# A recurrent state kernel with two gated layers: the state product moved to four 64-row by 64-column tiles, behind the state's update

## The chip, the cores and the metric

The kernel runs on one core of a Trainium2 chip. The metric is the device time of one execution in microseconds (us), taken as the median of three runs. TensorE (PE in the rows) does the matrix products, VectorE (DVE) and ScalarE (ACT) the elementwise work and the copies out of PSUM, GpSimd (POOL) elementwise work in SBUF, SyncE (SP) issues the transfers.

## The reference, cut to what matters

```python
# r, k, v, w: (4 batches, 8 heads, 768 steps, 48), u: (8, 48)
for t in range(S):
    cur = einsum('bhd,bhe->bhde', u * k[t], v[t])
    y[t] = einsum('bhd,bhde->bhe', r[t], state + cur)
    state = w[t][..., None] * state + einsum('bhd,bhe->bhde', k[t], v[t])
x = y as (3072 tokens, 384)
x = (sigmoid(x @ w_gate) * (x @ w_val)) @ w_out       # 384 -> 1536 -> 384
g = x @ w2_in                                          # 384 -> 2048
out = where(g > 0, g, exp(min(g, 0)) - 1) @ w2_out     # -> 384
```

## The kernel before, in words

The time axis is cut into six blocks of 128 steps. The four batches are cut into two halves of two, so attention runs in 12 rounds q, each one block of one half: 2 batches (b, or i) of 4 head pairs (p), 2 heads (e) in each pair, 16 heads of 48 channels in all. A round is a list of steps (STAGES, L48): transposes of w, r and k (Tw, Tr, Tk), six levels L1 to L6 of a triangular score matrix, the transpose back of the decayed k (KT), then the two steps this case is about. **Y** makes the output: for each head, V against the score matrix A (the score product, L617) plus the old state ST against the decayed r (RP) (the state product, L623), both accumulated in PSUM. **S** makes the state's growth, k against v (L631). Each step exists for b = 0 and b = 1. VectorE then adds the growth to the decayed state SW and writes ST (L951).

The score product uses all 128 rows of the array and 48 columns; head e = 0 writes PSUM partitions 0 to 47 and head e = 1 partitions 64 to 111, so the two heads stand in two column tiles. The state product has the same shape: ST holds head e on its own 64 rows and zeros on the others, and the moving RP of the pair carries both heads. One bank holds Y of one batch.

TensorE's program is one written order (PROGRAM): in it the attention steps are spread between the thirds of the first gated layer (L657 gate and value, L666 the layer's output), by the weights EVEN and SHORT. Set m = 0 is round 0, set 1 is round 1, both 256 tokens wide; from set 2 on a set is two rounds and 512 tokens wide. All engines walk the same list. The attention steps share three PSUM banks in turn (NBK, bank_of, bank_free): a step waits until the bank of three fills before it has been read. The two calls of S share one bank.

After Y, ScalarE copies the bank into xs (heads of pairs 0 to 2) and y3 (pair 3), both calls of Y in turn (L755 to L766), SyncE moves y3 into the free partitions of xs with six transfers (move_y, L375 on), ScalarE rounds xs to xh and VectorE takes the rest as xl (split_y), and then the set's first L657 can start. VectorE patches the diagonal of A with two masked copies per round (L941, in its KT steps); call b of Y waits for the copy of its batch (d_diag).

The weights of the first layer are split into high and low parts while round 0 and set 0 run (L993). After 640 us only the second layer is left (L682, L690).

In the compiled program of the kernel before, each of these fp32 products is two pairs of weight load and matmul, one behind the other and on the same tile; both pairs appear in the rows, so 192 products are x384.

Of the kernel before, what the change touches and what calls it, by code (L numbers as in the profile page):

```python
# [13 lines left out]
def build(nc, r, k, v, w, u, w_gate, w_val, w_out, w2_in, w2_out, out):  # L14
# [16 lines left out]
    B, H, S, D = r.shape  # L31
    P = 128
# [12 lines left out]
    assert 2 ** NL == P and HD == KC * P and D <= HP  # L45


    STAGES = ["Tw", "Tr", "Tk"] + [f"L{i}" for i in range(1, NL)] + ["KT", "Y", "S"]  # L48
    NBK = 3
    EVAC = 8  # L50
    PLACE = {"r": 0, "k": 1, "w": 2}
# [50 lines left out]
    for j in range(F1):  # L102
# [5 lines left out]
    EVEN = {**{(name, b): 1 for name in STAGES for b in range(U)},  # L108
            **{(name, b): 0.7 for name in STAGES[:3] for b in range(U)}, ("Tk", 1): 2.5,
            **{(f"L{li}", b): 2 * b for li in range(1, NL) for b in range(U)},  # L110
            ("KT", 1): 3, ("Y", 0): 0, ("Y", 1): 0, ("S", 0): 0, ("S", 1): 2}

    SHORT = {**{(name, b): x for name, x in (("Tw", 1.6), ("Tr", 1.6), ("Tk", 1.6), ("L1", 5), ("L2", 5), ("L3", 5), ("L4", 4),
                                             ("L5", 2.5), ("L6", 2.5)) for b in range(U)},
             **{(f"L{li}", b): 2 * x * b for li, x in ((1, 5), (2, 5), (3, 5), (4, 4), (5, 2.5), (6, 2.5)) for b in range(U)},
             ("Tk", 1): 4, ("KT", 0): 1, ("KT", 1): 4, ("Y", 0): 0, ("Y", 1): 0, ("S", 0): 0, ("S", 1): 2}

    def spread(dense, parts, room, share):

# [59 lines left out]
    with ctx:  # L179
# [145 lines left out]
        def _(sp):  # L325
# [23 lines left out]
            def load_v(q):  # L349
                n, hf = q // HALF, q % HALF  # L350
                if n > 0:

                    sp.wait_ge(s_att, count("a", q - HALF, "S", 1))
                for b in range(U):
                    dst = V[:, hf, b * PR:(b + 1) * PR, :, :].rearrange("p g e d -> p (g e) d")
                    sp.dma_start(dst, v[hf * U + b, :, n * P:(n + 1) * P, :].rearrange("h t d -> t h d")
                                 ).then_inc(v_loaded[hf], 16)
# [73 lines left out]
            for m in range(NS - 1):  # L431
                for q in range(2, NQ):
                    if phase["a", q, "Tk", 1] == m and q + 1 < NQ:
                        load_half(q + 1)
                        load_v(q + 1)
                        load_shift(q + 1)
                    if phase["a", q, "S", 1] == m:
                        move_y(q)
                store_x2(m)

# [104 lines left out]
        def _(pe):  # L545
# [20 lines left out]
            def attention(q, name, b):  # L566
                hf = q % HALF
                bank = ps[:, bank_of("a", q, name, b), :]
                pairs = range(b * PR, (b + 1) * PR)
                if name[0] == "T" or name == "KT":  # L570
                    if name == "KT":
                        pe.wait_ge(p_k, level(q, NL - 1, b))
                        src = K
                    else:
                        if b == 0 and q == 0:
                            pe.wait_ge(d_zero, STAGES.index(name) + 1)
                        if b == 0:
                            pe.wait_ge(nat_loaded[PLACE[name[1]]], 32 * (q + 1))
                        src = nat[:, PLACE[name[1]]]
                    bank_free("a", q, name, b)  # L580
                    for p, g in enumerate(pairs):
                        last = nc.tensor.transpose(bank[:, p * P:(p + 1) * P], src[:, g, :], ident[:])  # L582
                    last.then_inc(s_att, 1)
                elif name[0] == "L":
                    li = int(name[1:])
                    L = 2 ** li
                    pe.wait_ge(d_r, level(q, li - 1, b))
                    pe.wait_ge(p_k, level(q, li - 1, b))
                    bank_free("a", q, name, b)
                    if li < NL - 1:  # L590

                        C = COLS[li]
                        for g in pairs:
                            for c in range(P // C):
                                own = slice(c * C, (c + 1) * C)
                                Rb = R[:, :, g, own].rearrange("q e (i two l) -> q e i two l", two=2, l=L)
                                last = mm(bank[own, g * C:(g + 1) * C].rearrange("p (e i l) -> p e i l", e=2, l=L),  # L597
                                          K[:, g, own], Rb[:, :, :, 1, :], start=True, stop=True)
                    else:

                        for g in pairs:
                            for e in range(2):
                                last = mm(bank[e * L:(e + 1) * L, g * L:(g + 1) * L], K[:, g, 0:L], R[:, e, g, L:P],  # L603
                                          start=True, stop=True)
                    last.then_inc(s_att, 1)
                elif name == "Y":
                    pe.wait_ge(d_mask, masked(q, NM - 1))
                    if b == 0:
                        pe.wait_ge(a_score, (NL - NM) * (q + 1))
                        pe.wait_ge(v_loaded[hf], 32 * (q // HALF + 1))  # L610
                        wait(pe, d_s, 2 * (q - 1))
                    bank_free("a", q, name, b)

                    pe.wait_ge(d_diag, 2 * q + b + 1)
                    for p, g in enumerate(pairs):
                        for e in range(2):
                            mm(bank[e * HP:e * HP + D, p * P:(p + 1) * P], V[:, hf, g, e, :], A[:, g, e, :],  # L617
                               start=(p == 0), stop=False, skip_group_check=True)
                    pe.wait_ge(a_rp, 2 * q + b + 1)
                    pe.wait_ge(d_r, level(q, NL - 1, b))  # L620
                    for p, g in enumerate(pairs):
                        for e in range(2):
                            last = mm(bank[e * HP:e * HP + D, p * P:(p + 1) * P], ST[:, hf, g, e, :], RP[:, g, :],  # L623
                                      start=False, stop=True, skip_group_check=True)
                    last.then_inc(s_att, 1)
                else:
                    pe.wait_ge(a_evac, EVAC * q + 6 + b + 1)
                    bank_free("a", q, name, b)
                    for p, g in enumerate(pairs):
                        for e in range(2):  # L630
                            last = mm(bank[e * HP:e * HP + D, g * D:(g + 1) * D], KM[:, g, e * HP:e * HP + D],  # L631
                                      V[:, hf, g, e, :], start=True, stop=True)
                    last.then_inc(s_att, 1)
# [75 lines left out]
        def _(act):  # L709
# [3 lines left out]
            def attention(q, name, b):  # L713
# [38 lines left out]
                            last = copy(RP[rows, b * PR:(b + 1) * PR, 0:L], R[rows, e, b * PR:(b + 1) * PR, 0:L])  # L752
                        last.then_inc(a_rp, 1)

                elif name == "Y":  # L755
                    act.wait_ge(s_att, count("a", q, name, b))
                    if b == 0:
                        wait(act, xs_loaded, 16 * MOVES * q)
                    if b == 0 and q == 1:
                        act.wait_ge(d_wlo, NR1 + ONCE)  # L760
                    elif b == 0 and q >= HALF:
                        act.wait_ge(d_xlo, KC * (set_of(q - HALF) + 1))
                    bank = ps[:, bank_of("a", q, name, b), :].rearrange("p (c t) -> p c t", c=PR)
                    t = hf * TH + b * P
                    copy(xs[:, :, t:t + P], bank[:, 0:KC, :])
                    copy(y3[:, b, :], bank[:, KC, :]).then_inc(a_y, 1)  # L766

            def split_y(m):
                n, halves = SETS[m]
# [95 lines left out]
        def _(dve):  # L865
# [28 lines left out]
            def attention(q, name, b):  # L894
# [42 lines left out]
                elif name == "KT":  # L937
                    dve.wait_ge(a_score, (NL - NM) * (q + 1))
                    dve.wait_ge(d_near, 2 * (q + 1))
                    i = P // 2  # L940
                    nc.vector.copy_predicated(  # L941
                        A[:, pairs].rearrange("p g e (i j) -> p (g e) i j", j=2),
                        masks[:, 0, :].bitcast(I32).unsqueeze(1).unsqueeze(3).to_broadcast([P, 2 * PR, i, 2]),
                        near[:, 2 * b * PR:2 * (b + 1) * PR].unsqueeze(2).to_broadcast([P, 2 * PR, i, 2])).then_inc(d_diag, 1)
                elif name == "S" and b == 1:
                    dve.wait_ge(p_sw, 2 * (q + 1))
                    dve.wait_ge(s_att, count("a", q, name, b))
                    new = bank[:, 0:G * D].rearrange("p (g d) -> p g d", g=G)
                    for e in range(2):
                        rows = slice(e * HP, e * HP + D)  # L950
                        tt(ST[rows, hf, :, e, :], SW[rows], new[rows], ALU.add).then_inc(d_s, 1)  # L951
# [5 lines left out]
                if (q, name, b) == (0, "L4", 0):  # L957
                    sum_after(q)
                elif (q, name, b) == (0, "L4", 1) or (q > 0 and (name, b) == ("Tw", 1)):
                    sum_own(q)  # L960
                elif (name, b) == ("S", 1) and q + 1 < NQ:
                    sum_after(q + 1)

            def split_y(m):
# [104 lines left out]
```

## Time and profile before

| what | value |
|---|---|
| median of 3 runs | 1128.24 us (1127.53 to 1129.59) |
| profiled execution | 1124.52 us |
| its span, first to last instruction | 1122.8 us |
| TensorE busy | 1062.5 us, 95% |
| VectorE, ScalarE, GpSimd busy | 663.4, 482.6, 268.2 us |
| mean granted TensorE clock | 0.977 |
| the chain that ended last, by engine | TensorE 85%, VectorE 8% |

The profiled execution is 3.7 us below the median of the runs. A matmul's recorded length is modelled and longer than the time it keeps the engine, so the distance between starts is what to read.

### The profile page before, as it was taken

How to read it: one execution, taken by the hardware profiler on the slowest of the kernel's cores; microseconds unless marked ns; L12 is line 12 of the kernel's file. 1: busy time of each engine (PE TensorE's matmuls, PEld its weight loads, DVE VectorE, ACT ScalarE, POOL GpSimd, SP SyncE). 2: the span in 40 equal slices, each digit the busy share in tenths (PEclk: the TensorE clock that was granted, in tenths of full speed). 3: DMA queues.
4: the chain of work that ended last, by engine and by line, in shares of the span. 5: the costliest groups of instructions: out<-in, count | busy, mean ns of one | idle time of the engine just before them, and what ended most of it. 6: DMA issues, size and time to landing. Idle time of an engine off the chain costs nothing.

```text
span 1122.8 us, 19998 instructions
## 1 busy us (share of the span) xinstructions
PE 1062.5 (95%) x8124; PEld 921.1 (82%) x8124; DVE 663.4 (59%) x914; ACT 482.6 (43%) x895; POOL 268.2 (24%) x258
## 2 busy tenths in 40 slices
PE   4677789999999999999999999999999999999998
PEld 4576778878787888888787888799899999999998
DVE  6878687787948785876678433353434333343433
ACT  2535433534343344334343333464445454454543
POOL 8424162444615351624253100000000000000000
PEclk7699999999999999999999999999999999999999
DMA  7573504041213404050500051120101010010000
GB/s 142 81 134 86 96 2 68 20 65 31 39 46 51 67 2 81 17 68 5 92 5 1 5 155 57 46 82 1 57 2 57 1 43 14 1 57 1 29 1 29
DMA packets 146651, 51.44 MB, mean 46 GB/s; under 512 B 116352, under 2 KB 144256, under 8 KB 146560
## 3 DMA queue, kind: packets, MB, share of 16 engines
q1 hardware_dynamic: 146560, 50.16, 22.4%
q8 instruction: 65, 1.06, 0.4%
q14 instruction: 26, 0.21, 0.1%
HBM read 39.52 MB, written 9.44 MB: 44 GB/s over the span
## 4 chain that ended last, share of the span: by engine, by line
PE 85%; DVE 8%; issue 2%; ACT 2%; SPq 1%; DMA 1%; POOL 0%; DVEq 0%; POOLq 0%; ACTq 0%
PE ps L657 26%; PE ps L690 18%; PE ps L682 17%; PE ps L666 11%; PE ps L597 5%; PE ps L582 3%; PE ps L617 2%; PE ps L623 2%; DVE RKW L879 1%; DVE A L941 1%; DVE A L922 1%; DVE RKW L883 1%; DVE WS L993 1%; PE ps L603 1%; PE ps L631 1%
## 5 line engine op out<-in xcount | busy, mean ns | idle before, releaser
L657 PE MATMUL ps<-xh,WS 128*128 128x512 f32 (+1 forms) x1008 | 255.0, 372 | 19.5 <-DVE xl L968 8.0
L711 ACT ACTIVATE hh<-work 128x512 fp32r<-128x512 f32 (+1 forms) x180 | 108.6, 603 | 297.0 <-DVE work L983 215.0
L657 PEld LDWEIGHTS ps<-xh,WS 128*128 128x128 f32 x1008 | 173.1, 192 | 48.7 <-DVE WS L993 7.7
L690 PE MATMUL ps<-WS,hh 128*128 128x384 f32 x768 | 195.6, 336 | 0.6 <-DVE hl L972 0.6
L972 DVE TENSOR_TENSOR hl<-work,hh 128x512 fp32r<-128x512 f32 (+1 forms) x180 | 130.8, 727 | 96.7 <-ACT hh L711 96.2
L666 PE MATMUL ps<-hh,WS 128*128 128x512 f32 (+1 forms) x504 | 160.7, 373 | 7.1 <-DVE hl L972 7.0
L513 POOL TENSOR_TENSOR RKW<-RKW,WL 128x256 f32<-128x256 f32 x144 | 124.2, 881 | 165.7 <-PE ps L597 141.0
L1010 DVE SCALAR_TENSOR_TENSOR work<-work,ps 128x512 f32<-128x512 f32 x96 | 66.0, 687 | 165.4 <-ACT work L827 165.4
L682 PE MATMUL ps<-xh,WS 128*128 128x512 f32 x576 | 161.5, 392 | 0.0
L690 PEld LDWEIGHTS ps<-WS,hh 128*128 128x128 f32 x768 | 139.8, 188 | 8.1 <-DVE hl L972 1.1
L657 PE MATMUL ps<-xl,WS 128*128 128x512 f32 (+1 forms) x504 | 133.0, 373 | 0.0
L690 PE MATMUL ps<-WS,hl 128*128 128x384 f32 x384 | 128.8, 335 | 0.0
L682 PEld LDWEIGHTS ps<-xh,WS 128*128 128x128 f32 x576 | 106.9, 188 | 17.0
L666 PEld LDWEIGHTS ps<-hh,WS 128*128 128x128 f32 x504 | 93.0, 190 | 25.6 <-DVE hl L972 10.8
L879 DVE TENSOR_TENSOR RKW<-RKW,WL 128x512 f32<-128x512 f32 x120 | 97.3, 840 | 19.0 <-PE ps L597 18.5
L825 ACT ACTIVATE work<-ps 128x512 f32<-128x512 f32 x96 | 57.2, 596 | 109.1 <-PE ps L682 109.1
L657 PEld LDWEIGHTS ps<-xl,WS 128*128 128x128 f32 x504 | 86.7, 192 | 13.8
L597 PEld LDWEIGHTS ps<-RKW 128*64 128x64 f32 x1920 | 67.2, 147 | 30.1 <-DVE RKW L879 18.7
L983 DVE TENSOR_TENSOR work<-work,ps 128x512 f32<-128x512 f32 (+1 forms) x84 | 51.1, 608 | 68.3 <-PE ps L657 57.1
L666 PE MATMUL ps<-hl,WS 128*128 128x512 f32 (+1 forms) x252 | 91.0, 361 | 0.0
L785 ACT ACTIVATE work<-ps 128x512 f32<-128x512 f32 (+1 forms) x84 | 45.0, 536 | 99.8 <-PE ps L657 98.7
L597 PE MATMUL ps<-RKW 128*64 128x64 f32 x1920 | 76.5, 235 | 11.8 <-POOL RKW L513 5.9
(70 smaller groups left out, 1280.6 us busy)
## 6 DMA issues: line engine op xcount, KB each, us to landing
nat<-in_w_dram SPq DMA_DIRECT2D x24, 192.0 KB, 3.6
nat<-in_r_dram SPq DMA_DIRECT2D x24, 192.0 KB, 4.9
nat<-in_k_dram SPq DMA_DIRECT2D x24, 192.0 KB, 5.3
V<-in_v_dram SPq DMA_DIRECT2D x24, 192.0 KB, 4.9
x_scratch<-work SPq DMA_DIRECT2D x12, 384.0 KB, 3.3
nat<-x_scratch SPq DMA_DIRECT2D x6, 768.0 KB, 6.0
out_dram<-A SPq DMA_DIRECT2D x5, 768.0 KB, 4.3
RKW<-in_moe_w_in_dram SPq DMA_DIRECT2D x16, 192.0 KB, 2.4
```

Of the source, the lines that this page charges most:

```text
L513: gp.tensor_tensor(Kb[:, :, :, 0, :], Kb[:, :, :, 0, :], Wb[:, :, :, 1].to_broadcast([P, PR, P // (2 * L), L]), ALU.mult).then_inc(p_k, 1)
L597: last = mm(bank[own, g * C:(g + 1) * C].rearrange("p (e i l) -> p e i l", e=2, l=L), K[:, g, own], Rb[:, :, :, 1, :], start=True, stop=True)
L657: last = mm(ps[:, VAL if val else GATE, t], gate_w(a, val, j, c), xp[b][:, c, t], start=(i == 0 and c == 0), stop=(i == 2 and c == KC - 1))
L666: last = mm(ps[:, ACC + i, t], down_w(a, j, i), hp[b][:, j % 2, t], start=(j == 0 and at == 0), stop=(j == F1 - 1 and at == 2))
L682: last = mm(ps[:, UP2 + j % 4, :], up2_w(a, j, c), xp[b][:, c, :], start=(i == 0 and c == 0), stop=(i == 2 and c == KC - 1))
L690: last = mm(ps[:, ACC2 + b, 0:HD], hp[ap][:, j % 2, b * P:(b + 1) * P], down2_w(wp, j), start=(j == 0 and i == 0), stop=(j == F2 - 1 and i ...
L711: return nc.scalar.activation(o, i, ACT.Copy)
L825: nc.scalar.activation(sig, ps[:, UP2 + j % 4, :], ACT.Relu, scale=-1.0).then_inc(a_relu, 1)
L879: last = tt(Rb, Rb, Wb.unsqueeze(1).unsqueeze(3).to_broadcast([P, 2, n, L]), ALU.mult)
L972: tt(hl[:, j % 2, t], h[:, t], f32(hh[:, j % 2, t]), ALU.subtract).then_inc(d_lo, 1)
L983: tt(h[:, t], sig[:, t], ps[:, VAL, t], ALU.mult).then_inc(d_h, 1)
L1010: nc.vector.scalar_tensor_tensor(h, sig, -1.0, ps[:, UP2 + j % 4, :], ALU.add, ALU.max).then_inc(d_elu, 1)
```

## The change

The step S now stands before Y, in both calls. Y's two calls no longer are batches but heads: call b makes the score products of head e = b for both batches, batch 0 into PSUM partitions 0 to 47 and batch 1 into 64 to 111 of its bank. The state products of both heads all stand in the second call, in the order pair, head, batch; each takes only the 64 rows on which its head lies, so row half e and column half i give four tiles, and the two heads go to two banks. The first call of Y waits for both masked copies. ScalarE does all of Y's copies after the second call, 64 partitions at a time: eight instructions where there were four. VectorE's state addition and the reading of the next v wait for the second call of Y; the bank of S is given back only then.

```diff
-    STAGES = [...] + ["KT", "Y", "S"]
+    STAGES = [...] + ["KT", "S", "Y"]
-            ("KT", 1): 3, ("Y", 0): 0, ("Y", 1): 0, ("S", 0): 0, ("S", 1): 2}
+            ("KT", 1): 3, ("Y", 0): 0, ("S", 0): 0, ("S", 1): 0, ("Y", 1): 2}
...
-                    sp.wait_ge(s_att, count("a", q - HALF, "S", 1))
+                    sp.wait_ge(s_att, count("a", q - HALF, "Y", 1))
...
                 elif name == "Y":
-                    pe.wait_ge(d_mask, masked(q, NM - 1))
                     if b == 0:
+                        pe.wait_ge(d_mask, masked(q, NM - 1))
                         pe.wait_ge(a_score, (NL - NM) * (q + 1))
+                        pe.wait_ge(d_diag, 2 * (q + 1))
                         pe.wait_ge(v_loaded[hf], 32 * (q // HALF + 1))
+                    bank_free("a", q, name, b)
+                    for p in range(PR):
+                        for i in range(U):
+                            g = i * PR + p
+                            last = mm(bank[i * HP:i * HP + D, p * P:(p + 1) * P], V[:, hf, g, b, :], A[:, g, b, :],
+                                      start=(p == 0), stop=False, skip_group_check=True)
+                    if b == 1:
                         wait(pe, d_s, 2 * (q - 1))
-                    bank_free("a", q, name, b)
-                    pe.wait_ge(d_diag, 2 * q + b + 1)
-                    for p, g in enumerate(pairs):
-                        for e in range(2):
-                            mm(bank[e * HP:e * HP + D, p * P:(p + 1) * P], V[:, hf, g, e, :], A[:, g, e, :],
-                               start=(p == 0), stop=False, skip_group_check=True)
-                    pe.wait_ge(a_rp, 2 * q + b + 1)
-                    pe.wait_ge(d_r, level(q, NL - 1, b))
-                    for p, g in enumerate(pairs):
-                        for e in range(2):
-                            last = mm(bank[e * HP:e * HP + D, p * P:(p + 1) * P], ST[:, hf, g, e, :], RP[:, g, :],
-                                      start=False, stop=True, skip_group_check=True)
+                        pe.wait_ge(a_rp, 2 * (q + 1))
+                        pe.wait_ge(d_r, level(q, NL - 1, 1))
+                        for p in range(PR):
+                            for e in range(2):
+                                rows, into = slice(e * HP, (e + 1) * HP), ps[:, bank_of("a", q, name, e), :]
+                                for i in range(U):
+                                    g = i * PR + p
+                                    last = mm(into[i * HP:i * HP + D, p * P:(p + 1) * P], ST[rows, hf, g, e, :], RP[rows, g, :],
+                                              start=False, stop=True, skip_group_check=True)
                     last.then_inc(s_att, 1)
...
-                elif name == "Y":                      # ScalarE
+                elif name == "Y" and b == 1:
                     act.wait_ge(s_att, count("a", q, name, b))
...
-                    copy(xs[:, :, t:t + P], bank[:, 0:KC, :])
-                    copy(y3[:, b, :], bank[:, KC, :]).then_inc(a_y, 1)
+                    for e in range(2):
+                        rows = slice(e * HP, (e + 1) * HP)
+                        for i in range(U):
+                            t = hf * TH + i * P
+                            heads = ps[i * HP:(i + 1) * HP, bank_of("a", q, name, e), :].rearrange("p (c t) -> p c t", c=PR)
+                            copy(xs[rows, :, t:t + P], heads[:, 0:KC, :])
+                            last = copy(y3[rows, i, :], heads[:, KC, :])
+                        last.then_inc(a_y, 1)
...
-                elif name == "S" and b == 1:           # VectorE
+                elif name == "Y" and b == 1:
                     dve.wait_ge(p_sw, 2 * (q + 1))
                     dve.wait_ge(s_att, count("a", q, name, b))
-                    new = bank[:, 0:G * D].rearrange("p (g d) -> p g d", g=G)
+                    new = ps[:, bank_of("a", q, "S", 0), :][:, 0:G * D].rearrange("p (g d) -> p g d", g=G)
```

## Rows read from the trace of the kernel before

**Rows 1.** Stretches of the run: length, busy us per engine (instructions), granted clock, DMA.
```profile
53.60:222.00 168.40, 137.85 (x1608) 128.95 (x1609) 126.86 (x187) 69.97 (x164) 61.78 (x60) 0.94 0.37 68
222.00:640.00 418.00, 417.51 (x3819) 340.70 (x3818) 309.44 (x398) 165.73 (x320) 168.81 (x156) 1.00 0.25 39
```
**Rows 2.** Groups of instructions by form: busy us, mean ns of one, idle before.
```profile
L617 PE MATMUL ps<-A,V 128*48 128x128 f32 x384 | 26.5, 281 | 9.6 <-DVE A L941 9.6
L623 PE MATMUL ps<-RKW,ST 128*48 128x128 f32 x384 | 26.1, 279 | 0.0
L711 ACT ACTIVATE RKW<-ps 64x512 f32<-64x512 f32 x48 | 28.4, 591 | 5.7 <-PE ps L582 5.2
L711 ACT ACTIVATE xs<-ps 128x384 f32<-128x384 f32 x24 | 11.7, 489 | 32.6 <-PE ps L623 32.6
L711 ACT ACTIVATE y<-ps 128x128 f32<-128x128 f32 x24 | 6.5, 272 | 0.0
```
**Rows 3.** Timeline of TensorE, round 10: start us, length us, then the instructions.
```profile
580.28 1.08 PE L617 MATMUL ps<-A,V 128*48 128x128 f32 x16
581.19 1.04 PE L623 MATMUL ps<-RKW,ST 128*48 128x128 f32 x16
...
583.81 0.89 PE L631 MATMUL ps<-V,RKW 128*48 128x48 f32 x32
584.63 0.97 PE L657 MATMUL ps<-xl,WS 128*128 128x512 f32 x3
...
587.50 0.60 PE L582 MATMUL ps<-ident,nat 128*128 128x128 f32 x4
```
**Rows 4.** L617 alone in short stretches: matmuls present, then weight loads present, clock.
```profile
580.27:580.30 0.03, 0.02 (x2) 0.02 (x2) 1.00 0.00 0
580.30:580.42 0.12, 0.12 (x2) 0.12 (x4) 1.00 0.00 0
```
**Rows 5.** Timelines of VectorE, TensorE and SyncE at the end of round 0.
```profile
41.83 2.10 DVE L941 COPY_PREDICATED A<-masks,near 128x1024 f32<-128x1024 int32 x1
...
44.07 1.08 PE L617 MATMUL ps<-A,V 128*48 128x128 f32 x16 [0.46 <-DVE A L941]
...
46.75 3.77 SPq L380 DMA_DIRECT2D xs<-y  x6
...
48.14 1.06 PE L582 MATMUL ps<-ident,nat 128*128 128x128 f32 x8 [0.37 <-DVE ST L951]
...
53.58 0.89 PE L657 MATMUL ps<-xh,WS 128*128 128x256 f32 x3 [4.38 <-DVE xl L968]
```
**Rows 6.** TensorE in two stretches of round 0: busy us (instructions), granted clock, DMA.
```profile
40.00:43.40 3.40, 3.40 (x32) 0.50 0.11 37
43.40:46.80 3.40, 2.94 (x68) 0.99 0.00 0
```
**Rows 7.** Timeline of ScalarE behind round 1.
```profile
121.52 0.38 ACT L785 ACTIVATE work<-ps 128x256 f32<-128x256 f32 x1 [1.26 <-PE ps L657]
```
**Rows 8.** Timelines of TensorE and ScalarE, end of round 2.
```profile
167.16 1.08 PE L617 MATMUL ps<-A,V 128*48 128x128 f32 x16 [0.85 <-DVE A L941]
...
170.78 0.38 ACT L785 ACTIVATE work<-ps 128x256 f32<-128x256 f32 x1 [0.97 <-PE ps L657]
...
178.97 0.69 PE L597 MATMUL ps<-RKW 128*64 128x64 f32 x16 [2.42 <-POOL RKW L513]
```
**Rows 9.** Timelines of TensorE and ScalarE, end of round 3 and split of set 2.
```profile
207.70 1.08 PE L617 MATMUL ps<-A,V 128*48 128x128 f32 x16 [0.85 <-DVE A L941]
...
216.74 1.66 ACT L711 ACTIVATE xh<-xs 128x512 fp32r<-128x512 f32 x3
```
**Rows 10.** Timelines of VectorE, SyncE and ScalarE in the full-width sets (rounds 10, 5).
```profile
578.20 2.96 DVE L941 COPY_PREDICATED A<-masks,near 128x1024 f32<-128x1024 int32 x1
...
313.17 4.08 SPq L380 DMA_DIRECT2D xs<-y  x6
...
322.97 1.66 ACT L711 ACTIVATE xh<-xs 128x512 fp32r<-128x512 f32 x3
```

More of the change, by code:

```diff
@@ L45, in build @@
     assert 2 ** NL == P and HD == KC * P and D <= HP
-    STAGES = ["Tw", "Tr", "Tk"] + [f"L{i}" for i in range(1, NL)] + ["KT", "Y", "S"]
+    STAGES = ["Tw", "Tr", "Tk"] + [f"L{i}" for i in range(1, NL)] + ["KT", "S", "Y"]
     NBK = 3
@@ L115, in build @@
              **{(f"L{li}", b): 2 * x * b for li, x in ((1, 5), (2, 5), (3, 5), (4, 4), (5, 2.5), (6, 2.5)) for b in range(U)},
-             ("Tk", 1): 4, ("KT", 0): 1, ("KT", 1): 4, ("Y", 0): 0, ("Y", 1): 0, ("S", 0): 0, ("S", 1): 2}
+             ("Tk", 1): 4, ("KT", 0): 1, ("KT", 1): 4, ("Y", 0): 0, ("S", 0): 0, ("S", 1): 0, ("Y", 1): 2}
     def spread(dense, parts, room, share):
@@ L436, in _ @@
                         load_shift(q + 1)
-                    if phase["a", q, "S", 1] == m:
+                    if phase["a", q, "Y", 1] == m:
                         move_y(q)
@@ L627, in attention @@
                     pe.wait_ge(a_evac, EVAC * q + 6 + b + 1)
+                    if b == 0:
+                        pe.wait_ge(v_loaded[hf], 32 * (q // HALF + 1))
                     bank_free("a", q, name, b)
@@ L753, in attention @@
                         last.then_inc(a_rp, 1)
-                elif name == "Y":
+                elif name == "Y" and b == 1:
                     act.wait_ge(s_att, count("a", q, name, b))
-                    if b == 0:
-                        wait(act, xs_loaded, 16 * MOVES * q)
-                    if b == 0 and q == 1:
+                    wait(act, xs_loaded, 16 * MOVES * q)
+                    if q == 1:
                         act.wait_ge(d_wlo, NR1 + ONCE)
-                    elif b == 0 and q >= HALF:
+                    elif q >= HALF:
                         act.wait_ge(d_xlo, KC * (set_of(q - HALF) + 1))
-                    bank = ps[:, bank_of("a", q, name, b), :].rearrange("p (c t) -> p c t", c=PR)
-                    t = hf * TH + b * P
-                    copy(xs[:, :, t:t + P], bank[:, 0:KC, :])
-                    copy(y3[:, b, :], bank[:, KC, :]).then_inc(a_y, 1)
+                    for e in range(2):
[6 more added lines that the diff above has]
+                        last.then_inc(a_y, 1)
             def split_y(m):
@@ L960, in attention @@
                     sum_own(q)
-                elif (name, b) == ("S", 1) and q + 1 < NQ:
+                elif (name, b) == ("Y", 1) and q + 1 < NQ:
                     sum_after(q + 1)
```

## The prediction

> **What bounds the kernel now.** I read the stretches of the run first. From 222 to 640 us TensorE is busy 417.5 of 418.0 us at the full clock: there every microsecond of matmul work added or taken away moves the end [rows 1]. Before 222 us it isn't full: 137.9 of 168.4 us from 53.6 on, with VectorE at 126.9 [rows 1]; rounds 0 to 3 lie there, and the chain from a round's last score to the first matmul of its set runs through several engines. So I looked next at the groups, to see what the two products cost, then at the timelines of a round in either stretch.
>
> In a full stretch (round 10) TensorE starts the score products at 580.28, S at 583.81 and the next L657 at 584.63: 3.53 us for the four calls of the two sums, 0.88 us a call, and 0.82 for S [rows 3]. Both products cost the same (26.5 and 26.1 us busy for 384 records, some of it at half clock) [rows 2]. The state product is thus 1.75 us a round, 21 us over 12 rounds.
>
> **The state product.** Sixteen products a round stay, with 32 records. What can change is how many run at once. A call's 16 records take 0.88 us, 55 ns apart on average. A transpose streams the same 128 fp32 columns over the whole array, and 8 of them take 1.06 us; without the last one's recorded 0.27 that is 0.11 us from one to the next [rows 3, 5]. So a record keeps its tile 0.11 us, and two run together on the two column tiles already. On four tiles there could be four: 0.44 us a call, 0.88 us saved a round, 10.5 us in all.
>
> Whether there are four hangs on the order. A product is two records on one tile, one behind the other. In order they are A1 A2 B1 B2 C1 C2 D1 D2. If a matmul can't pass the one before it, A2 waits for A1, B1 starts with A2, B2 waits for B1, C1 starts with B2: one pair per 0.11 us whether there are two tiles or four. If B1 could pass the waiting A2, a group's first four records would start together. The short stretches at the start of a call speak for the first: two matmuls are there at once, and for the next 0.12 us still two, while four weight loads are there already [rows 4]. B1's weights were loaded and its tile was idle, yet it didn't start. I take a gain of 0; the bounds are 0 and 10.5 us.
>
> The Trainium skill, in "TensorE: Matmul & The Clock Gate", Part 3, What overlaps and what doesn't, says that matmuls start and end strictly in program order, which agrees with those rows; under Measured speedup vs the span model the same part gives 10.6 times for 16 tiles, whose matmuls go to a new tile each. By its in-order rule the state product gains nothing here, by its span model 10.5 us; no run shown here has four tiles.
>
> **Round 0.** The second masked copy ends at 43.93 and Y's second call starts at 44.07 [rows 5]. Before, one call (1.75 us of scores and state) lay behind that copy, and the transfers of y3 began at 46.75, 0.93 us after it: one pair of ScalarE copies (0.49 + 0.27 = 0.76 us) and 0.17 of hand-over [rows 2, 5]. Now both calls wait for both copies, so 3.5 us lie behind it: +1.75. Behind that stand four pairs of ScalarE copies instead of one, and half the partitions save nothing: 64 partitions by 512 columns take 0.59 us, in line with 0.49 for 128 by 384 [rows 2]. 3 x 0.76 = +2.3. Together +4.05 us until the transfers, and from there to the set's first L657 (53.58) nothing but the same chain [rows 5]; ScalarE's copies of round 1's transposes are queued behind Y's, and TensorE's Tw behind the bank of S, which the addition now frees later.
>
> The clock adds to it. TensorE worked from 40.00 to 43.40 at half clock and had 0.99 from then on [rows 6]. Now S alone stands before the copies' end, so at 44.07 the engine comes out of idling. If it needs as long again (until 46.8), 2.73 us at half do 1.37 of the 3.5, and Y ends 1.37 later. Between +4.05 and +5.4 I take +4.7, the middle.
>
> **Rounds 1 to 3.** Round 1: TensorE has no gap for the copies; ScalarE is held 2.3 us longer just before the sigmoid at 121.52, where 1.26 us of idling cover part [rows 7]. 0 to 1.0; I take 0.5. Round 2: Y's second call again waits for the copy, at 167.16 [rows 8]. Behind it stood 1.75 + 0.82 us, now 3.5: +0.93. ScalarE was free for the sigmoid at 170.78; now Y ends at 170.66 and its copies at 170.66 + 0.17 + 4 x 0.76 = 173.9, +3.1, and queued behind are the sigmoid and the copies of round 3's transposes, on which GpSimd and then TensorE wait (2.42 us idle at 178.97) [rows 8]. +0.93 to +3.1; I take 2.0. Round 3: the same +0.93; the transfers start at 207.70 + 3.5 + 3.2 = 214.4 instead of 207.70 + 1.75 + 0.93 = 210.4, and the rounding of set 2 at 216.74 stands behind them [rows 9]. Six transfers take 3.8 us to issue [rows 5], so of these +4.05 less than 2.5 us can be hidden, and landing takes some of those. +0.93 to +4.05; I take 2.4.
>
> **Rounds 4 to 11.** S first hides the second masked copy: it ends at 581.16, S at 581.10 [rows 3, 10]. If the copy came later, TensorE would stand for the difference. The bank of S is free after the addition, some 1.3 us behind Y's end at 584.7, and its next user starts at 587.50 [rows 3]: hidden. ScalarE's extra 2.3 us: transfers would start at 315.5 instead of 313.17 and take 4.1 to issue, the rounding is at 322.97 [rows 10]: hidden, unless ScalarE comes late for the sigmoid; uncovered it would be 2.3 us a round. New is a third tile shape, 128 by 64, then 64 by 64. Going into the two-tile shape shows as a first call of 0.91 against 0.88 us, 0.03 us; what the way back costs no row separates [rows 3]. I take 0.15 us a round, 1.2 in all, of 0 to 2.4.
>
> The Trainium skill, "TensorEngine Tiling (Array Packing)", Key Properties, says that a change of the tiling mode drains TensorE, not a change of tile; it gives no price, so the bounds stay those of the rows.
>
> **Sum.** 4.7 + 0.5 + 2.0 + 2.4 + 1.2 = +10.8 us; bounds +5.9 (4.05 + 0 + 0.93 + 0.93 + 0) and +16.0 (5.4 + 1.0 + 3.1 + 4.05 + 2.4). The profiled execution took 1124.5 us, which gives 1135.3; the median of the runs shown is 3.7 higher, 1128.2, so I forecast 1139.0, own range 1134 to 1144.
>
> **Rivals.**
> - *Four tiles at once* (not slower). In rounds where TensorE is full, the four state calls' share shrinks from 1.75 to 0.88 us: -10.5 against +10.8, about 1128.5, from 1124 to 1134 by the bounds of the early rounds. It makes the kernel faster as soon as rounds 0 to 3 cost less than 9 us. For it: pairs do overlap on two tiles. Against it: the start of a call [rows 4]. Chance 0.30 (faster 0.15, same 0.08, slower 0.07).
> - *The early delays are swallowed.* TensorE idles 30 us between 53.6 and 222 [rows 1]; if these gaps wait for VectorE or the weights and not for the rounds, only the shape changes and a microsecond or so remain: 1130. Against it: the first L657 stands idle 4.38 us for xl [rows 5]. Chance 0.10 (faster 0.03, same 0.04, slower 0.03).
> - *Row tiles get in each other's way*, so that each of the 32 records stands alone at 0.11 us: 3.5 instead of 1.75 us a round, +21 on top, 1160. No row has a row tile, for or against. Chance 0.05, slower.
> - The forecast, no gain and early delays: 0.55, slower.
>
> Changes under 0.2% (2.3 us) can't be told from none. Faster 0.18, same 0.12, slower 0.70. The range 1124 to 1145 leaves out the last rival and the far ends.
>
> **What would show it.** Right: 16 state products at 1.75 us a round in the full stretch, their starts still in pairs; the first L657 near 58; the transfers of y3 3.2 us behind Y's end; ScalarE busy about 18 us more. Wrong: state products at 0.9 us a round; a first L657 before 56; a stretch from 222 to 640 that grew by more than 3 us, which would mean that ScalarE's copies aren't hidden there.

## The result: 0.6% slower, by two errors of the forecast that partly cancel

| | before | changed |
|---|---|---|
| median of 8 runs each | 1126.46 us (1123.48 to 1129.59) | 1133.41 us (1130.67 to 1135.74) |
| profiled execution, span | 1124.52, 1122.8 us | 1130.67, 1128.9 us |
| TensorE, ScalarE busy | 1062.5, 482.6 us | 1061.5, 498.2 us |

The ratio is 1.006, 95% interval 1.004 to 1.008: slower by 7 us, where 10.8 were forecast. The range of 1134 to 1144 was counted from a median of 1128.2 for the kernel before; its eight runs here have 1126.46, and the changed kernel's median of 1133.41 lies 0.6 us below that range. The sum is right in sign and rough size, but in good part by luck. The state product became much cheaper, which the forecast put at nothing, and the rounds before 222 us lost more than it said.

The groups of the changed kernel by form (answering to [rows 2]): the state product, now L629, is busy 14.6 us where it was 26.1; ScalarE's 48 + 48 copies take 35.8 where 24 + 24 took 18.2.

```profile
L617 PE MATMUL ps<-A,V 128*48 128x128 f32 x384 | 26.7, 298 | 11.9 <-issue 11.9
L719 ACT ACTIVATE xs<-ps 64x384 f32<-64x384 f32 x48 | 23.3, 485 | 49.9 <-PE ps L629 49.3
L629 PE MATMUL ps<-RKW,ST 64*48 64x128 f32 x384 | 14.6, 295 | 0.0
L719 ACT ACTIVATE y<-ps 64x128 f32<-64x128 f32 x48 | 12.5, 260 | 0.0
```

The timeline of TensorE in round 10 (S is L639, the gate L665; against [rows 3]): S starts at 587.49, the scores at 588.58, the state product at 590.47, the gate at 591.49.

```profile
587.49 0.93 PE L639 MATMUL ps<-V,RKW 128*48 128x48 f32 x32
588.58 1.96 PE L617 MATMUL ps<-A,V 128*48 128x128 f32 x32 [0.17 <-issue]
590.47 1.09 PE L629 MATMUL ps<-RKW,ST 64*48 64x128 f32 x32
591.49 0.73 PE L665 MATMUL ps<-xl,WS 128*128 128x512 f32 x2
```

So 16 state products take 1.02 us instead of 1.75, and the whole group of S and Y 4.00 instead of 4.35. Odd rounds, in which Y doesn't wait for the second masked copy, take 3.62 (round 11: S at 635.38, state at 637.98). And L629 alone in short stretches (matmuls, then weight loads present, as in [rows 4]): four matmuls are there at the start, not two, and four more about 0.15 us later.

```profile
590.46:590.50 0.04, 0.03 (x4) 0.04 (x4) 1.00 0.00 0
590.53:590.60 0.07, 0.07 (x4) 0.07 (x8) 1.00 0.00 0
590.61:590.64 0.03, 0.03 (x8) 0.03 (x8) 1.00 0.00 0
```

Behind the masked copies of round 0 (timelines of VectorE, TensorE, SyncE; against [rows 5]): the copy ends at 46.22, the scores take 3.6 us, the state product 1.7, the transfers of y3 start at 54.46 and the first gate product at 61.19.

```profile
44.14 2.08 DVE L952 COPY_PREDICATED A<-masks,near 128x1024 f32<-128x1024 int32 x1
...
46.43 3.65 PE L617 MATMUL ps<-A,V 128*48 128x128 f32 x32 [6.69 <-issue]
50.02 1.70 PE L629 MATMUL ps<-RKW,ST 64*48 64x128 f32 x32
...
54.46 3.77 SPq L380 DMA_DIRECT2D xs<-y  x6
...
61.19 0.98 PE L665 MATMUL ps<-xh,WS 128*128 128x256 f32 x3 [4.80 <-DVE xl L979]
```

Round 2 (against [rows 8]), and below it the busy time of every engine and the granted clock in two stretches there: TensorE idles 3.38 us, S being done, and then runs all of Y at half clock. Before, it idled 0.85 us ahead of the second call of Y, and that call took 1.75 us, the time of full clock.

```profile
172.02 3.66 PE L617 MATMUL ps<-A,V 128*48 128x128 f32 x32 [3.38 <-issue]
175.60 1.96 PE L629 MATMUL ps<-RKW,ST 64*48 64x128 f32 x32
```
```profile
168.70:172.00 3.30, 0.00 (x0) 0.01 (x1) 3.30 (x3) 0.00 (x0) 3.22 (x2) 0.82 0.00 0
172.00:177.40 5.40, 5.38 (x64) 4.78 (x64) 0.91 (x1) 0.00 (x0) 1.76 (x2) 0.50 0.01 3
```

Set 2 starts at 229.70 where it started at 219.34 (VectorE's xl just before it, at 227.75 against 217.39): 10.4 us lost by then. The spans differ by 6.1, so 4.3 us come back in rounds 4 to 11, four times about 0.35 and four times about 0.72.

```profile
229.70 0.97 PE L665 MATMUL ps<-xh,WS 128*128 128x512 f32 x3 [1.97 <-DVE xl L979]
```

### The profile page after: what moved, and what is told of

The parts are those of the page before. It is cut to its first block, busy times and chain, and to the rows that moved or that the text cites. A ratio compares the mean times of both kernels' runs of the same rounds, so it can differ in the third digit from the quotient of the medians.

```text
span 1128.9 us, 20012 instructions
## 1 busy us (share of the span) xinstructions
PE 1061.5 (94%) x8124; PEld 914.7 (81%) x8124; DVE 665.5 (59%) x914; ACT 498.2 (44%) x943; POOL 267.0 (24%) x258
## 4 chain that ended last, share of the span: by engine, by line
PE 84%; DVE 6%; issue 4%; ACT 3%; SPq 2%; DMA 1%; POOL 0%; DVEq 0%; POOLq 0%; ACTq 0%
PE ps L665 25%; PE ps L698 18%; PE ps L690 17%; PE ps L674 11%; PE ps L597 5%; PE ps L582 3%; PE ps L617 2%; DVE RKW L890 1%; PE ps L629 1%; PE ps L639 1%; PE ps L603 1%; DVE A L933 1%; DVE RKW L894 1%; ACT RKW L719 1%; SPq L335 1%
## 5 line engine op out<-in xcount | busy, mean ns | idle before, releaser
L665 PE MATMUL ps<-xh,WS 128*128 128x512 f32 (+1 forms) x1008 | 254.2, 371 | 18.9 <-DVE xl L979 8.2
L665 PEld LDWEIGHTS ps<-xh,WS 128*128 128x128 f32 x1008 | 172.4, 191 | 49.0 <-DVE WS L1004 7.1
L665 PE MATMUL ps<-xl,WS 128*128 128x512 f32 (+1 forms) x504 | 132.4, 371 | 0.0
L665 PEld LDWEIGHTS ps<-xl,WS 128*128 128x128 f32 x504 | 86.2, 191 | 14.6 <-issue 1.1
```

Of the source, the lines that this page charges most:

```text
L665: last = mm(ps[:, VAL if val else GATE, t], gate_w(a, val, j, c), xp[b][:, c, t], start=(i == 0 and c == 0), stop=(i == 2 and c == KC - 1))
```

## The experiments

Ratios are against the kernel before, run beside each on the same chip; the changed kernel stands at 1.006. The edits are cut to what matters, and some lines stand for code in words. A statement about one round comes from one traced execution.

**Two diagonal tiles.** In the kernel before:

```diff
-    mm(bank[e*HP:e*HP+D, ...], ST[:, hf, g, e, :], RP[:, g, :], ...)
+    mm(bank[e*HP:e*HP+D, ...], ST[e*HP:(e+1)*HP, hf, g, e, :], RP[e*HP:(e+1)*HP, g, :], ...)
```

> The kernel before, with one edit: each state product takes only the 64 rows of its own head, so head 0 uses the tile rows 0-63, columns 0-63 and head 1 the tile rows 64-127, columns 64-127. Two tiles as before, same order, same copies, same banks. Theory A (a record keeps its tile about 0.11 us and the four-tile gain comes from four tiles being busy at once): two tiles stay two records at a time, a state call stays at 0.88 us in the full stretch, total 1126 to 1129. Theory B (the engine's time for a record goes with the rows it takes, whatever the tiles): a state call falls to about 0.5 us, 9 us less in all, about 1117.

Measured: 1132.01 us, ratio 1.0053 (1.0034 to 1.0072). Slower by 6 us, which neither theory had. TensorE's timeline in round 10:

```profile
581.64 1.08 PE L617 MATMUL ps<-A,V 128*48 128x128 f32 x16
582.66 1.08 PE L623 MATMUL ps<-RKW,ST 64*48 64x128 f32 x16
583.66 1.08 PE L617 MATMUL ps<-A,V 128*48 128x128 f32 x16
584.67 1.08 PE L623 MATMUL ps<-RKW,ST 64*48 64x128 f32 x16
585.68 0.92 PE L631 MATMUL ps<-V,RKW 128*48 128x48 f32 x32
```

Half the rows buy nothing, so theory B falls. Theory A's two at a time stays (the records still start in pairs), but each call takes 1.01 us instead of 0.88: every one of the four changes between 128- and 64-row tiles in a round costs 0.13 us. 12 x 4 x 0.13 = 6.2 us is as much as the whole loss.

**The order alone.** In the kernel before, S stands ahead of Y, and the addition, the load of v and the release of S's bank behind Y:

```diff
-    STAGES = [...] + ["KT", "Y", "S"]
+    STAGES = [...] + ["KT", "S", "Y"]
...
-                elif name == "S" and b == 1:      # VectorE's addition
+                elif name == "Y" and b == 1:
```

> The kernel before, with S moved ahead of Y and the state addition, the load of the next v and the release of S's bank behind Y's second call; Y itself stays one call per batch, on two tiles, with its old waits and copies. If the early loss of the changed kernel comes from Y's calls both waiting for both masked copies and from ScalarE's copies, this order alone costs nothing: first L657 within 1 us of before, total 1125 to 1129. Rival: the loss comes from the order (the clock falls because TensorE has nothing left to do but Y, or the bank of S is given back late): first L657 2 to 5 us later and a total of 1130 or more.

Measured: 1125.3 us, 0.9995 (0.9981 to 1.0009). The order costs nothing that these runs can tell, as forecast.

**ScalarE's copies in halves.**

```diff
-                    copy(xs[:, :, t:t + P], bank[:, 0:KC, :])
-                    copy(y3[:, b, :], bank[:, KC, :]).then_inc(a_y, 1)
+                    for e in range(2):
+                        rows = slice(e * HP, (e + 1) * HP)
+                        copy(xs[rows, :, t:t + P], bank[rows, 0:KC, :])
+                        last = copy(y3[rows, b, :], bank[rows, KC, :])
+                    last.then_inc(a_y, 1)
```

> The kernel before, with ScalarE's copies of Y cut in halves of 64 partitions: eight instructions a round instead of four, each call's still behind its call. One more pair (about 0.65 us) stands on the chain to the first L657. If ScalarE's copies matter only on that chain and behind rounds 1 to 3: +0.7 to +2.5 us, 1127 to 1129. Rival: ScalarE's extra 1.3 us a round is felt in every round, +8 us or more, 1135.

Measured: 1128.39 us, 1.0013 (0.9998 to 1.0027). Small, as expected; by itself not clear of zero.

**The four tiles undone alone.** In the changed kernel:

```diff
-    mm(into[...], ST[rows, hf, g, e, :], RP[rows, g, :], ...)
+    mm(into[...], ST[:, hf, g, e, :], RP[:, g, :], ...)
```

> The changed kernel, with the state product taking all 128 rows again (its other half of the stationary is zeros), so only two column tiles are used; layout, order and copies stay as changed. It undoes the four tiles alone. Theory A and B both: a round's state products go back from 1.02 to 1.75 us in the full stretch, 0.73 us x 12 = 9 us slower than the changed kernel, about 1142. Rival: the rounds before 222 us wait for other engines anyway and only the eight later ones count, +6 us, 1139.

Measured: 1142.35 us, 1.0151 (1.0129 to 1.0173). The four tiles are worth 0.9% or 9 to 10 us; all else in the change costs 1.5% or 17 us.

**Which neighbours run at once.** One timed and traced execution of the changed kernel in which only the loops' order differs by round (1133.01 us):

```diff
+    lists = {5: p, i, e;  6: e, i, p;  7: i, p, e;  8: e, p, i;
+             9: p, then (0,0) (1,1) (0,1) (1,0);  10: two diagonals apart}   # innermost last
+    scores in rounds 6 and 7: i, p instead of p, i
```

> The changed kernel with the products of a round written in another order, round by round (p pair, e head and row half, i batch and column half; the innermost varies fastest). Round 4 and 11: p, e, i as changed. Round 5: p, i, e (neighbours differ in the row half). Round 6: e, i, p, and scores i, p (four neighbours on one tile). Round 7: i, p, e, scores i, p (one column half for eight products, row halves in turn). Round 8: e, p, i (one row half for eight products, column halves in turn). Round 9: diagonal neighbours, all four tiles in each pair p. Round 10: only two diagonal tiles for eight products, then the other two. Theory A (a record keeps its tile 0.11 us, and records of other tiles run at once where they are near in the queue): rounds 5 and 9 as round 4, about 0.9 us; rounds 7, 8 and 10 about 1.75 us (two tiles); round 6 state up to 3.5 us and scores of rounds 6 and 7 up to 3.5 us (one tile). Theory C (a record takes 0.055 us, column tiles don't run at once, only row halves do): scores of rounds 6 and 7 stay at 1.75 us, state of round 7 0.9 us, of round 8 1.75 us.

From start to start of the next group, us:

| round | neighbours in the state product | state | scores |
|---|---|---|---|
| 4 | as changed | 1.02 | 1.89 |
| 5 | row half alternates | 1.02 | 1.85 |
| 9 | diagonal pairs | 1.02 | 1.85 |
| 7 | two tiles of one column half for 8 products | 1.50 | 2.41 |
| 8 | two tiles of one row half for 8 products | 1.50 | 1.88 |
| 10 | two diagonal tiles for 8 products | 1.49 | 1.89 |
| 6 | one tile for 4 products | 2.44 | 2.42 |

The timeline of round 6 (scores L618, state L635, gate L671):

```profile
376.29 2.48 PE L618 MATMUL ps<-A,V 128*48 128x128 f32 x32 [0.18 <-issue]
378.71 2.51 PE L635 MATMUL ps<-RKW,ST 64*48 64x128 f32 x32
381.15 0.97 PE L671 MATMUL ps<-xl,WS 128*128 128x512 f32 x3
```

Theory A holds in its ranking: what counts is how many tiles lie close together in the order. Theory C falls, since the scores get slower when neighbours share a column tile.

The sizes are milder than theory A's 1.75 and 3.5 us, and the start of the state product of round 6 shows why. There the first eight records in the order stand on one tile. The rows give the records of L635 that are present in a stretch, then the weight loads:

```profile
378.72:378.84 0.12, 0.12 (x1) 0.12 (x2) 1.00 0.00 0
378.70:379.18 0.48, 0.47 (x4) 0.47 (x5) 1.00 0.00 0
378.70:379.20 0.50, 0.49 (x6) 0.49 (x7) 1.00 0.00 0
```

One tile starts a record every 0.11 us (the first gap is 0.15). Four start in the first 0.48 us, and then two within the next 0.02: the fifth of the first tile and, beside it, the ninth in the order, the first on the next tile. Three records of the first tile haven't started yet. The next two tiles follow at the same distance of 0.48 us; had each waited until the eighth record before it had started, it would have been 0.77 or more, and the group 3.2 us instead of 2.44. So a record on a free tile does pass records that wait for a busy one, which the forecast had ruled out.

**Four tiles only from round 4, or only before.** Rounds 0 to 3 (or 4 to 11) use one call of Y per batch again, S ahead of Y throughout:

```diff
-                    Y by heads, on four tiles, in every round
+                    Y by heads, on four tiles, if q >= 4; by batches, on two tiles, below
```
```diff
-                    Y by heads, on four tiles, in every round
+                    Y by heads, on four tiles, if q < 4; by batches, on two tiles, from there on
```

> The changed kernel in rounds 4 to 11; in rounds 0 to 3 Y is one call per batch again, on two full-row tiles, with its own copy waits and ScalarE copies behind each call (S stays ahead of Y). If the four tiles pay in the full stretch and all loss lies before it: first set-2 matmul as before, then 0.35 us less in each even and 0.72 us in each odd round: -4.3 us, about 1121.5. Rival: part of the loss lies in rounds 4 to 11: 1126 or more.

> The opposite of the run before: rounds 0 to 3 as changed, rounds 4 to 11 one call of Y per batch on two full-row tiles (S ahead of Y). If the loss lies in the early rounds: before + 7 to 10 us, 1133 to 1136, and the first matmul of set 2 8 to 10 us later than before. Rival: 1128 or less, the early delays are swallowed and the loss comes from later.

Measured: late 1119.95 us, 0.9939 (0.9915 to 0.9963), early 1138.5 us, 1.0102 (1.0078 to 1.0127). The loss lies before round 4, the gain after it: +1.0% and -0.6%, which is 1.004 together, the lower end of the changed kernel's interval. Both are larger than expected (12 us and not 7 to 10; 6 us and not the 4.3 that the rows give). VectorE's xl of set 2 starts at 218.59 in the late kernel and at 228.45 in the early one, in the changed one at 227.75:

```profile
218.59 1.90 DVE L1025 TENSOR_TENSOR xl<-xs,xh 128x512 fp32r<-128x512 f32 x3
```
```profile
228.45 1.90 DVE L1025 TENSOR_TENSOR xl<-xs,xh 128x512 fp32r<-128x512 f32 x3 [1.40 <-ACT xh L757]
```

**State product first.** One call per batch, two tiles, S ahead of Y, within a call:

```diff
-    wait(d_diag); scores of the batch; state product of the batch
+    state product of the batch; wait(d_diag); scores of the batch
```

> The kernel before with S ahead of Y and, within each call of Y, the state product ahead of the score product, so that it runs while TensorE waits for the masked copies; two tiles, one call per batch. Where a call waits for its copy (rounds 0, 2, 3) 0.88 us less stand behind it: first L657 about 0.9 us earlier, 2 to 3 us in all, 1123 to 1125. Rival: the clock or other engines take it back, 1126.

Measured: 1122.95 us, 0.996 (0.9945 to 0.9974): 3 to 5 us faster than the kernel before, as expected or a little more.

**Both together.** Rounds 0 to 3 as in the last run, rounds 4 to 11 with four tiles, in the even ones the state product first:

```diff
+    heads = q >= 4
+    state_first = q < 4 or q % 2 == 0
```

> S ahead of Y. Rounds 0 to 3: one call of Y per batch on two full-row tiles, state product ahead of scores, as in the run with the state first. Rounds 4 to 11: the changed kernel's calls per head with four tiles, and in the even rounds, where Y waits for the second masked copy, the state product ahead of the scores. If the parts add up: -3.3 us (early, state first) - 6.3 us (four tiles late) - 0.2 x 4: about 1116. Rival: both parts save the same idling, 1119 to 1120.

Measured: 1118.99 us, 0.9914 (0.9881 to 0.9947). It beats the kernel before and the changed one. The ratio is what the parts add up to (-0.4% and -0.6%), but its interval reaches over the late run's 0.9939, so a gain beyond the four tiles is likely and not shown.

**Heads everywhere, state product first; then also ScalarE's copies per call.**

```diff
-    call 0: scores of head 0;  call 1: scores of head 1, state product of both
+    call 0: state product of both, scores of head 0;  call 1: scores of head 1
```
```diff
-                elif name == "Y" and b == 1:     # ScalarE: both banks
+                elif name == "Y":                # ScalarE: the bank of head b
```

> The changed kernel with the state product in front of both score calls in every round (four tiles, calls per head, all of ScalarE's copies behind the second call as changed). What stands behind the second masked copy in rounds 0, 2 and 3 loses the state product (1.0 us at full clock, 1.7 at half). If that is part of the early loss: 3 to 5 us less than the changed kernel, 1128 to 1130. Rival: the early loss comes from ScalarE's copies and the clock alone, 1132 to 1134.

> As the run before this one, and ScalarE copies a head's bank behind that head's call, so two of the four pairs (1.3 us) lie beside the second score call and no longer behind it. If ScalarE's copies on the chain are a second part of the early loss: another 1.3 us at each of rounds 0 to 3, 2 to 5 us less than the run before, 1124 to 1127. Rival: no difference to it.

Measured: 1127.9 us, 0.9982 (0.9959 to 1.0006), and 1122.66 us, 0.9935 (0.9909 to 0.9962). Against the changed kernel the first edit gives back 0.8% (9 us), the second another 0.5% (5 us). So the state product behind the masked copies, with the half clock that fell on it, and ScalarE's copies behind the second call are the two large parts of the loss. The second gives the upper end of what was expected, the first far more than its 3 to 5 us. The rounds from 4 on hardly have a part in that: they take 3.76 us each, where even ones had 4.00 and odd ones 3.62, 0.4 us less in all. In round 2 of this execution the scores ran at full clock (1.88 us to the next start against 3.58):

```profile
169.25 1.09 PE L657 MATMUL ps<-RKW,ST 64*48 64x128 f32 x32
...
172.64 1.95 PE L608 MATMUL ps<-A,V 128*48 128x128 f32 x32 [2.30 <-DVE A L998]
```

The clock there isn't settled by the idling before it: in the second of the two kernels TensorE idled the same 2.30 us in round 2, and the scores took 3.31 us.

```profile
171.59 3.38 PE L608 MATMUL ps<-A,V 128*48 128x128 f32 x32 [2.30 <-DVE A L990]
```

**The clock.** In the changed kernel TensorE repeats S while it waits:

```diff
                     if b == 0:
+                        for again in range({0: 4, 2: 4, 3: 1}.get(q, 0)):
+                            ... the 16 products of S into the same bank, start=True
                         ...
                         pe.wait_ge(d_diag, 2 * (q + 1))
```

> The changed kernel, and TensorE fills its wait for the masked copies with repeats of the S product into the same bank (same values written again): four in rounds 0 and 2, one in round 3; nothing waits for them but TensorE itself. If part of the early loss is that TensorE comes out of idling and runs Y at half clock: the scores of rounds 0 and 2 take about 1.9 instead of 3.66 us and the state product 1.1 instead of 1.7 to 2.0, some 5 us in all, 1128 to 1129. Rival: the clock is nothing but an accident of one execution, or the repeats only take their own time: 1133 or more.

Measured: 1130.82 us, 1.0039 (1.0024 to 1.0054). The scores of rounds 0 and 2 run at full pace:

```profile
46.45 1.95 PE L622 MATMUL ps<-A,V 128*48 128x128 f32 x32 [2.76 <-issue]
48.33 1.09 PE L634 MATMUL ps<-RKW,ST 64*48 64x128 f32 x32
...
171.13 3.05 PE L612 MATMUL ps<-V,RKW 128*48 128x48 f32 x128
174.75 1.96 PE L622 MATMUL ps<-A,V 128*48 128x128 f32 x32 [0.57 <-issue]
```

The median is 2 us below the changed kernel's, but the two intervals overlap: a gain is not shown, and neither the expected 5 us nor the rival's loss came. The repeats took the half clock away from Y, not from the stretch around it. From 51.5 to 235 us the mean clock is 0.90 with them and without, and 0.94 in the kernel before (TensorE's rows of the kernel before, of the changed one, and of this one):

```profile
51.50:235.00 183.50, 150.87 (x1708) 0.94 0.39 69
51.50:235.00 183.50, 144.78 (x1648) 0.90 0.33 63
51.50:235.00 183.50, 146.92 (x1784) 0.90 0.32 63
```

**The early loss, stage by stage.** The end of VectorE's second masked copy in each round serves as a mark. The table has the times from one mark to the next, and from round 3's to the first xl of set 2, in us; the columns behind the first are differences to the kernel before. Each column is one execution. The sums leave out what comes before round 0's copy, whose end differs between executions of the same program.

| from, to | before | changed | early only | heads, state first | and copies per call | repeats | forecast |
|---|---|---|---|---|---|---|---|
| round 0, round 1 | 70.4 | +4.9 | +6.3 | +4.4 | +2.5 | +3.7 | +4.7 |
| round 1, round 2 | 52.7 | -2.4 | +1.5 | -2.1 | -0.3 | +1.5 | +0.5 |
| round 2, round 3 | 40.6 | +3.8 | +4.0 | +0.3 | +1.4 | +1.7 | +2.0 |
| round 3, set 2 | 9.8 | +1.7 | +3.3 | +0.6 | -0.3 | +1.7 | +2.4 |
| sum | 173.5 | +8.1 | +15.1 | +3.2 | +3.3 | +8.6 | +9.6 |

## Why the forecast came out near, step by step

- **State product, taken at 0 (bounds 0 and -10.5): the step that failed.** It said that a matmul can't start past the record before it, so that four tiles stay one pair per 0.11 us. Measured is 1.02 instead of 1.75 us a round, and 9 to 10 us in the total (full rows: 1.0151 against 1.006). The runs with other orders show that records on other tiles start beside ones that wait, and before them. The evidence lay in [rows 4], and was read the wrong way round. By the forecast's own rule A2 waits 0.11 us for A1 and B1 starts with A2, so that the first 0.11 us hold one matmul. The rows show two, within 0.03 us of the call's start. Two is all that two tiles allow, so the four weight loads beside them said nothing of a block.
- **The record's price, 0.11 us on its tile and two at once: held.** Two diagonal tiles stay at two (0.88 us without the changes of shape), one tile for several products is slower.
- **Round 0, +4.7 of 4.05 to 5.4: held in size, not in its parts.** From the end of the second masked copy to the transfers it is 8.2 us against 2.8, +5.4. Y takes 3.5 more and not 2.4, though the state product is shorter, because all of it ran at half pace; ScalarE's copies take 1.9 more and not 2.3. The first gate product is 7.6 us later; 2.3 of that are the masked copies themselves, which ended later in this execution. Their times in round 0 differ between executions (the second ends at 39.9, 43.0 and 46.2 in the early-only, the full-rows and the changed kernel, whose program is the same up to there), so this part can't be put down to the change.
- **Rounds 1 to 3, +0.5, +2.0, +2.4: undersized in the total, and for certain only in round 2.** The early rounds alone cost 11.5 us (1.0102), with four tiles already; the forecast's sum for rounds 0 to 3 was 9.6, and less 4 x 0.73 for the tiles it would have been 6.7. The table has +3.8 and +4.0 for the stage of round 2, above the bound of 3.1; the stages of rounds 1 and 3 differ between executions by more than they could tell. Behind the copy of round 2 stood 2.6 us, with 0.93 more forecast; measured are 5.5 (172.02 to 177.49), +2.9. At full clock the two products take 1.89 + 1.02 = 2.9, so 2.6 of the 2.9 are the half clock. The forecast weighed the clock for round 0 alone. ScalarE's copies, put at up to 3.1 and 4.05 us there, weigh about as much as said: 5 us come back when half of them move beside the scores.
- **Change of shape, 0.15 us a round: held.** 0.13 us for each change; the changed kernel goes to the 64-row tiles once a round.
- **S first hides the masked copy in even rounds: no.** 0.34 us remain in each (the scores start 1.09 us behind S, 0.75 in odd rounds): the copy of round 10 ends at 588.37, 0.13 us behind S, and the scores start 0.2 us after it.
- **Bank of S, order, ScalarE from round 4 on: hidden, held** (0.9995 for the order; from set 2 on the traced execution gains 4.3 us, which is what S and Y save there).

The rival of four tiles at once, with a chance of 0.30, had its mechanism right, and its 10.5 us nearly too (9 to 10). So did the forecast's own sign of being wrong, a state product of 0.9 us a round. Its total of 1128.5 failed on the early rounds. The Trainium skill says in "TensorE: Matmul & The Clock Gate", Part 3, that matmuls start and end strictly in program order, and the forecast held [rows 4] to agree. The trace does not agree with it on the starts: the ninth record of round 6 starts when five of the eight before it have. The ends are modelled, so no row here tests them. The span model of the same part, taken for four tiles, came closer. The Trainium skill, "TensorEngine Tiling (Array Packing)", Key Properties, says that a change of the tiling mode drains the engine; the rows agree that such a change costs time, 0.13 us.

Open: how rounds 0 to 3 share the early loss. Two executions with the same early rounds, of the early-only and of the changed kernel, have the first xl of round 0 at 53.67 and 59.95 and that of set 2 at 228.45 and 227.75; the distance shrinks between the second masked copies of rounds 1 and 2, from 4.9 to 1.1 us. The stretches of half clock lay elsewhere in each, and single executions can't separate that. What the half clock costs in the total is open too. Settled is that the loss lies before round 4, and that about 14 us come back with the state product first and the copies call by call.

## What to carry to other kernels

Packing small products on four tiles pays where the engine is full, but its layout decides what stands behind the last input: here one bank per head put both sums and eight copies behind both masked copies. Put first what doesn't wait (the state product), let copies follow call by call, and keep the old layout where the chain between engines rules. Before you conclude from a trace that a queue blocks, write down what each of the two rivals would show in the same rows: here one matmul or two in the first 0.11 us.

## What the runs showed of the hardware

- fp32 products of 48 columns by 128: a record keeps its tile 0.11 us, and up to four records on four 64 by 64 tiles run at once (16 products in 1.02 us, on two tiles 1.75, in runs of four products on one tile 2.44). Whether neighbours differ in their rows, their columns or both makes no difference.
- A record on a free tile starts past records that wait for a busy one: with eight records on each tile in turn, the next tile starts 0.48 us after the one before it, when five of the eight have started.
- A change between 128- and 64-row tiles costs 0.13 us (calls of 1.01 instead of 0.88 us).
- After 3.4 us of idling TensorE ran 5.4 us of products at a granted clock of 0.50; with the wait filled by repeats it had 1.00 there. After 2.30 us of idling it ran the same products at 1.00 in one execution and at half pace in another. The repeats moved the half clock and didn't lessen it: the mean from 51.5 to 235 us was 0.90 with them and without.
- The clock's column says 1.00 for the first 51 us of the changed kernel's trace, while 32 score records take 3.65 us there, as they do at 0.50 in round 2, and 1.95 at 1.00. Where a trace's clock has no change on record yet, the matmuls' own pace is the better witness.
